# Search of thresholds in six rounds of 32, one-hot rows of 32, and attention's reversed scans over padded rows

**Profiler page.** The page is one execution under the profiler, slowest core; times in us unless marked ns, Lnnn a source line. Parts: engine busy times, 40 slices in busy tenths (PEclk is TensorE's granted clock), DMA queues, the critical chain, the costliest instruction groups (busy, mean ns, idle before and its releaser), DMA issues.

```text
span 841.8 us, 17518 instructions
## 1 busy us (share of the span) xinstructions
PE 784.9 (93%) x6242; PEld 740.7 (88%) x6242; DVE 600.5 (71%) x1245; ACT 360.0 (43%) x783; POOL 312.3 (37%) x329
## 2 busy tenths in 40 slices
PE   5999996239999999999999999999999999999997
PEld 3888875138989999999999999999999999999997
DVE  6999997796697668765876687578767775873211
ACT  4888884013534333523451435234423443343332
POOL 6666662011555113512440354036303521352223
PEclk9999998569999999999999999999999999999999
DMA  8577761033213101210230022012201310131000
GB/s 301 205 252 253 250 215 48 0 128 125 77 51 104 53 0 61 93 51 0 79 108 19 16 93 97 0 50 78 78 0 50 103 53 0 50 103 54 1 1 29
DMA packets 22408, 70.03 MB, mean 83 GB/s; under 512 B 2912, under 2 KB 9312, under 8 KB 22368
## 3 DMA queue, kind: packets, MB, share of 16 engines
q1 hardware_dynamic: 19296, 60.06, 20.7%
q0 software_dynamic: 3072, 9.44, 3.3%
HBM read 60.05 MB, written 9.44 MB: 83 GB/s over the span
## 4 chain that ended last, share of the span: by engine, by line
PE 73%; DVE 6%; issue 1%; ACT 1%; POOL 1%; DMA 1%; DVEq 0%
PE ps L1106 70%; PE ps L1066 1%; DVE at_q L849 1%; PE ps L1097 1%; DMA raw<-in_w 1%; PE ps L1088 0%; DVE w_lo L965 0%; DVE at_q L946 0%; POOL out L752 0%; DVE room L905 0%; DVE slot_add L918 0%; ACT w_out_hi L770 0%; DVE gate L1018 0%; DVE cuts L853 0%; DVE upto L901 0%
## 5 line engine op out<-in xcount | busy, mean ns | idle before, releaser
L738 POOL TENSOR_TENSOR act_lo<-gate,act_hi 128x384 fp32r<-128x384 f32 x128 | 149.0, 1164 | 348.1 <-ACT act_hi L805 347.9
L805 ACT ACTIVATE act_hi<-gate 128x384 fp32r<-128x384 f32 x128 | 67.3, 526 | 165.5 <-DVE gate L1018 161.3
L1106 PE MATMUL ps<-yT_hi,w_in_hi 128*128 128x384 f32 x384 | 133.0, 346 | 0.8 <-DVE gate L1018 0.7
L1106 PE MATMUL ps<-w_out_hi,act_hi 128*128 128x384 f32 x384 | 130.6, 340 | 0.6 <-POOL act_lo L738 0.6
L1018 DVE SCALAR_TENSOR_TENSOR gate<-gate,ps 128x384 f32<-128x384 f32 x128 | 70.7, 552 | 84.9 <-ACT gate L801 82.0
L1106 PE MATMUL ps<-yT_hi,w_in_lo 128*128 128x384 f32 x384 | 130.0, 338 | 0.0
L1106 PE MATMUL ps<-yT_lo,w_in_hi 128*128 128x384 f32 x384 | 129.5, 337 | 0.0
L1106 PE MATMUL ps<-w_out_hi,act_lo 128*128 128x384 f32 x384 | 128.9, 336 | 0.0
L1106 PE MATMUL ps<-w_out_lo,act_hi 128*128 128x384 f32 x384 | 128.6, 335 | 0.0
L801 ACT ACTIVATE gate<-ps,three 128x384 f32<-128x384 f32 x128 | 73.4, 574 | 69.9 <-PE ps L1106 69.3
L789 ACT ACTIVATE act_hi<-ps 128x384 fp32r<-128x384 f32 x64 | 31.5, 492 | 144.9 <-PE ps L1106 144.9
(11 more groups left out here) (182 smaller groups left out, 1581.4 us busy)
## 6 DMA issues: line engine op xcount, KB each, us to landing
raw<-in_w SPq DMA_DIRECT2D x48, 512.0 KB, 3.3
attn_wrk<-in_wrk SPq DMA_DIRECT2D x24, 768.0 KB, 4.7
attn_v<-in_v SPq DMA_DIRECT2D x24, 192.0 KB, 4.8
x_rows<-attn_x SPq DMA_DIRECT2D x24, 192.0 KB, 1.9
raw<-in_w_in SPq DMA_DIRECT2D x6, 512.0 KB, 6.1
raw<-in_w_out SPq DMA_DIRECT2D x6, 512.0 KB, 3.8
rows<-x_rows,gather_ids POOLq DMA_INDIRECT x24, 3.1
out<-rows,scatter_ids POOLq DMA_INDIRECT x24, 2.6
```

What stands on the lines that cost most here:

```text
L738: pool.tensor_tensor(act[1][:, (H1 + g) % 3, :], gate[:, g % 2, :], act[0][:, (H1 + g) % 3, :].bitcast(F32), ALU.subtract).then_inc(g_lo, 1)
L805: act_.activation(act[0][:, (H1 + g) % 3, :], gate[:, g % 2, :], ACT.Copy).then_inc(act_hi, 1)
L1106: last = pe.matmul(out_, w, d, start=start and n == 0, stop=stop and n == len(passes) - 1)
```

**Old kernel.**

| | us |
|---|---|
| median of 3 runs (840.99 to 842.10) | 842.06 |
| the profiled execution, its own time | 843.57 |
| its span in the profile | 841.8 |
| TensorE busy | 784.9 |
| VectorE busy | 600.5 |
| ScalarE busy | 360.0 |
| GpSimd busy | 312.3 |
| VectorE busy of the 21 us from 42 to 63 us | 20.58 |
| TensorE busy of the same 21 us | 21.00 |
| TensorE busy of the 592 us from 250 to 842 us | 585.31 |

**Task.**

```python
# r, k, v, w: (4, 8, 768, 48), u: (8, 48)
for t in range(S):
    cur = np.einsum('bhd,bhe->bhde', u[None] * kt, vt)
    y[:, :, t] = np.einsum('bhd,bhde->bhe', rt, state + cur)
    state = wt[:, :, :, None] * state + np.einsum('bhd,bhe->bhde', kt, vt)
# x: (3072, 384), 8 experts, cap = 384
order = np.argsort(-(x @ w_gate).flatten())
for idx in order:                      # best pair of token and expert first
    tok, e = idx // E, idx % E
    if assigned[tok] >= 0 or counts[e] >= cap: continue
    assigned[tok] = e; counts[e] += 1
for e in range(E):
    out[mask_e] = np.maximum(x[mask_e] @ w1[e], 0.0) @ w2[e]    # 384 -> 1024 -> 384
h = x @ w_in                           # 384 -> 2048
y = (h * np.clip(h + 3.0, 0.0, 6.0) / 6.0) @ w_out
```

**Modification.** In attention the decays `w` are laid out in rows of 129 with a zero in front, the four reversed scans become two over the padded rows, whose starting values lie in a PSUM bank; the first step's `w` is loaded by a transfer of its own, the gate's matrix one step later, and at the end only the sum of the logits' parts stands before the last masking. In the search 64 thresholds become 32, 5 rounds 6, and a weight load takes four tiles; VectorE adds up the four parts of the count. The names are sent in one-hot rows of 32, again four tiles to a weight load, and VectorE joins the four parts. The rounds and the steps after them move to other places of the loop.

```diff
-        w, r, k = ([wrk[:, b, i] for b in range(B)] for i in range(3))
+        wrk = sb("wrk", [128, B, WF + 1 + 2 * PAIRS * PT])
+        w = [wrk[:, b, 0:WF + 1] for b in range(B)]
+        finish = ps[:, 7].rearrange("p a t -> p (a t)")
+        finish_at = finish[:, 0:(PAIRS - 1) * (PT + 1) + 1:PT + 1]
+        SCANS = [(finish[:, 0:3 * PT + 2], 3 * PT + 2, WF - 1), (finish[:, 3 * PT + 3:2 * PT + 3:-1], PT, PT)]
...
                     if n == 0:
+                        sp.dma_start(w[0], io["wrk"][0][:, 0:WF + 1]).then_inc(w_in, 16)
+                        sp.dma_start(wrk[:, 0, WF + 1:], io["wrk"][0][:, WF + 1:]).then_inc(wrk_in[0], 16)
                         sp.dma_start(u[:, :, :], io["u"]).then_inc(u_in, 16)
+                    else:
+                        sp.dma_start(wrk[:, b, :], io["wrk"][n]).then_inc(wrk_in[b], 16)
+                    if n == 1:
                         sp.dma_start(pick_gate[:, :, :], io["pick_gate"]).then_inc(gate_in, 16)
...
+                    dve.reciprocal(finish_at, faded[b][:, ::-1, PT]).then_inc(over_ready, 1)
...
-                    dve.reciprocal(grow[:, :, PT - 1], faded[b][:, :, PT]).then_inc(over_ready, 1)
-                    for a in range(PAIRS):
-                        last = dve.tensor_tensor_scan(grow[:, a, PT - 2::-1], w[b][:, a, PT - 1:0:-1], zero.to_broadcast([128, PT - 1]),
-                                                      grow[:, a, PT - 1:PT], ALU.mult, ALU.add)
+                    for ends_in, count, top in SCANS:
+                        last = dve.tensor_tensor_scan(grow[:, top:top - count:-1], w[b][:, top + 1:top + 1 - count:-1], ends_in, 0.0,
+                                                      ALU.mult, ALU.add)
...
                     if n == STEPS - 1:
-                        choose_first()
+                        add_parts(slice(0, SUMMED - 1))
...
-            choose_copied(slice(STEPS - 3, SUMMED))
+            choose_copied()
...
-J = 64
-ROUNDS = 5
+J = 32
+ROUNDS = 6
+SIDE = PT // J
-LOCATE_AT, NAME_AT, GATHER_AT, CHOOSE_AT, XT_AT = 4, 9, 9, 12, 16
+LOCATE_AT, NAME_AT, GATHER_AT, CHOOSE_AT, XT_AT = 5, 9, 9, 12, 16
...
-                link(dve.tensor_tensor(rest[:, :], need[J:2 * J, :], counts[r][J:2 * J, E:2 * E], ALU.subtract))
+                for s in range(1, SIDE):
+                    at, to = slice(s * J, (s + 1) * J), (s + 1) % SIDE * J
+                    link(dve.tensor_tensor(rest[to:to + J, :], (need if s == 1 else rest)[at, :],
+                                           counts[r][at, s * E:(s + 1) * E], ALU.subtract))
...
-                over_t = [128, TILES, ET]
+                over_t = [128, TILES, SIDE * ET]
...
             def take_ids(e):
-                link(dve.tensor_copy(ids_f[:, :], ids_ps[:, ET:2 * ET]))
-                dve.scalar_tensor_tensor(gather_ids[:, :], ids_ps[:, 0:ET], float(PT), ids_f[:, :], ALU.mult, ALU.add)
...
+                runs = [joined[s * J:(s + 1) * J, :, :].rearrange("p c r -> p (c r)") for s in range(SIDE)]
+                own = [ids_ps[s * J:(s + 1) * J, s * 2 * SIDE * ET:(s + 1) * 2 * SIDE * ET] for s in range(SIDE)]
+                link(dve.tensor_copy(runs[1], own[0]))
+                for s in range(1, SIDE):
+                    link(dve.tensor_tensor(runs[(s + 1) % SIDE], own[s], runs[s], ALU.add))
+                for s in range(SIDE):
+                    at = slice(s * ET, (s + 1) * ET)
+                    dve.scalar_tensor_tensor(gather_ids[s * J:(s + 1) * J, :], joined[0:J, 0, at], float(PT), joined[0:J, 1, at],
+                                             ALU.mult, ALU.add).then_inc(ids_ready, 1)
...
-                    if more and i % 2 == 1 and i < H1 - 1:
-                        r = i // 2
-                        find_full(e, r)
-                        narrow(e, r)
-                        cut(e, r + 1)
+                    if more and i % 2 == 1:
+                        find_full(e, i // 2)
+                    if more and i % 2 == 0 and i > 0:
+                        narrow(e, i // 2 - 1)
+                        cut(e, i // 2)
...
                     if g == 0:
-                        compare(halves[1])
-                    if g == 2:
+                        find_full(e, ROUNDS - 2)
+                    if g == 1:
+                        narrow(e, ROUNDS - 2)
+                        cut(e, ROUNDS - 1)
+                    if g == 3:
                         find_full(e, ROUNDS - 1)
-                    if g == 3:
+                    if g == 4:
                         narrow(e, ROUNDS - 1)
                         candidates(e)
...
-                for t in range(0, TILES, 2):
+                for t in range(0, TILES, SIDE):
...
-                for t in range(TILES):
-                    last = pe.matmul(ids_ps, at_q[:, t, :], names[:, t, :, :].rearrange("p c t -> p (c t)"),
+                for t in range(0, TILES, SIDE):
+                    last = pe.matmul(ids_ps, at_q[:, t:t + SIDE, :].rearrange("p t j -> p (t j)"),
+                                     names[:, t:t + SIDE, :, :].rearrange("p t c r -> p (t c r)"),
...
-                    if more and g == 2:
-                        count(e, ROUNDS - 1)
-                    if more and g == 3:
-                        find_any(e, ROUNDS - 1)
+                    if more and g in (1, 3):
+                        count(e, ROUNDS - 2 + g // 2)
+                    if more and g in (2, 4):
+                        find_any(e, ROUNDS - 3 + g // 2)
```

More of the change, by code:

```diff
@@ L91, in sem @@
             return ctx.enter_context(nc.semaphore("attn_" + name))
-        wrk = sb("wrk", [128, B, 3, PAIRS, PT])
-        w, r, k = ([wrk[:, b, i] for b in range(B)] for i in range(3))
+        wrk = sb("wrk", [128, B, WF + 1 + 2 * PAIRS * PT])
+        w = [wrk[:, b, 0:WF + 1] for b in range(B)]
+        r, k = ([wrk[:, b, WF + 1 + i * PAIRS * PT:WF + 1 + (i + 1) * PAIRS * PT].rearrange("p (a t) -> p a t", a=PAIRS)
+                 for b in range(B)] for i in range(2))
         v = sb("v", [PT, B, PAIRS, 2 * D])
@@ L97, in attention @@
         faded = [fade[:, b, :].rearrange("p (a t) -> p a t", a=PAIRS) for b in range(B)]
-        grow = sb("grow", [128, PAIRS, PT])
+        grow = sb("grow", [128, WF])
+        grown = grow[:, :].rearrange("p (a t) -> p a t", a=PAIRS)
         rt = sb("rt", [128, B, PAIRS, PT])
@@ L258, in choose_copied @@
                                        AX.X, ALU.add))
[L259 to L266, removed]
+            def choose_copied():
+                add_parts(slice(SUMMED - 1, SUMMED))
+                known = logits[:, 0:SUMMED, :].rearrange("p t e -> p (t e)")
+                link(dve.tensor_reduce(ends[:, 0:1], known, AX.X, ALU.max))
+                link(dve.tensor_reduce(ends[:, 1:2], known, AX.X, ALU.min))
                 link(dve.tensor_scalar(ends[:, 1:2], ends[:, 1:2], -1.0, None, ALU.mult))
+                choose_value(slice(0, SUMMED))
+                choose_expert(slice(0, SUMMED))
             link(dve.memset(ones2[:, :], 1.0))
+            link(dve.memset(signs[:, 0:1], 1.0))
+            link(dve.memset(signs[:, 1:2], -1.0))
             def step(stage):
@@ L273, in step @@
                     n, b, c = now
-                    dve.wait_ge(wrk_in[b], 16 * (c + 1))
+                    if n == 0:
+                        dve.wait_ge(w_in, 16)
+                    else:
+                        dve.wait_ge(wrk_in[b], 16 * (c + 1))
                     wait(dve, state_ready, n + 1)
                     for a in range(PAIRS):
-                        last = dve.tensor_tensor_scan(faded[b][:, a, 1:PT + 1], w[b][:, a, :], zero.to_broadcast([128, PT]), 1.0,
+                        last = dve.tensor_tensor_scan(faded[b][:, a, 1:PT + 1], w[b][:, a * (PT + 1) + 1:(a + 1) * (PT + 1)], zero.to_broadcast([128, PT]), 1.0,
                                                       ALU.mult, ALU.add)
@@ L291, in step @@
                     wait(dve, y_ready, n - B + 1)
-                    dve.tensor_tensor(kt[:, b], k[b], grow[:, :, :], ALU.mult).then_inc(kt_ready, 1)
+                    if n == 0:
+                        dve.wait_ge(wrk_in[b], 16)
+                    dve.tensor_tensor(kt[:, b], k[b], grown[:, :, 1:PT + 1], ALU.mult).then_inc(kt_ready, 1)
                 if prev := stage(1):
@@ L404, in pick @@
                 pe.wait_ge(xT_ready, n + 1)
+                if n == 0:
+                    pe.wait_ge(gate_in, 16)
                 pe.wait_ge(own_copied, min(n + 3, STEPS - B))
@@ L601, in experts @@
         rank, one_to_J, not_run, fill, limit = tables.rank, tables.one_to_J, tables.not_run, tables.fill, tables.limit
-        to_127, tile_no, part_no, from_p, ones = tables.to_127, tables.tile_no, tables.part_no, tables.from_p, tables.ones
+        to_J, tile_no, part_no, from_p, ones = tables.to_J, tables.tile_no, tables.part_no, tables.from_p, tables.ones
         restart, shares, slot, waiting = tables.restart, tables.shares, tables.slot, tables.waiting
```

(78 more changed lines are left out.)

43 lines of the change are left out of this document (19 added, 24 removed).

**Forecast.** VectorE was taken to bound attention, TensorE everything from 197 us on. Gains of 6.5 + 1.2 + 2.3 + 1.5 + 5 = 16.5 us, with one part usually absorbed, gave 827 us, range 821 to 834 us.

**After the run.** Run time stayed within half a per cent, up by 0.39%.

The change makes the kernel slightly slower: 844.92 us as median of 7 runs (843.66 to 846.21) against 841.51 us before (840.97 to 843.83, 7 runs), a ratio of 1.0039 with a 95% interval from 1.0026 to 1.0053. The forecast was 827 us, with a range of 821 to 834 us.

What follows compares the result with a forecast made beforehand.

Steps and rivals of the forecast that it cites:

- Attention: The attention steps, their start and their end: 6.5 us from scans, 1.2 us from start, 2.3 us from end.
- scans 6.5: Attention: two scans over the same elements cost about 1.2 us instead of four at 1.58; 24 steps give 6.5 us.
- start 1.2: Start of attention: the first scan waits behind a 768 KB load; a third of those bytes lands about 1.2 us earlier.
- end 2.3: End of attention: seven of eight expert-choice instructions move behind the last masking, bringing the tail forward about 2.3 us.
- such a cap: Attention: TensorE's small gap probably limits the scans' gain, up to 0.37 us a step, to near 0.27 us.
- First search and naming: First search gains nothing (six rounds of 3.1 us against five of 3.68); with names and next-expert comparisons, 1.5 us together.
- The comparisons for the next expert: Part of the 1.5 us for first search and naming: these comparisons save 0.9 us.
- Loop, TensorE's part: Expert loop: fewer matmuls for rounds and names save TensorE 0.85 us an expert, seven times, 6 us.
- Loop, VectorE's part: Expert loop: VectorE now waits for two counts among the gates, which may return 1 us of the gain.
- The named way to slower: Two counts delay gates, TensorE stalls 2 us an expert, and element-by-element PSUM reads leave scans no shorter: about 848 us.
- chance of slower: Whole kernel: chance 0.04 of slower, against 0.94 faster and 0.02 same.

**Why the prediction was wrong.**

The forecast was a gain of about 15 us; the kernel became 3.4 us slower (844.9 us against 841.5). The main cause is VectorE's work in the loop over the experts, not TensorE's. For each expert the second layer goes in 16 steps, gate 0 to gate 15; TensorE needs VectorE's part of each, and behind that part VectorE does a piece of the search for the next expert. With the sixth round the closing of the experts stands behind gate 5 instead of gate 4 (of gates 0 to 15), while the sending of names, the choice and the weight splits stay. VectorE then has one gate less for its longest run (closing, assigning, naming, choice), falls behind, and TensorE, which bounds the loop, waits for it. It is shown by one edit of one number: in two kernels that have the new search one round short and differ only in whether closing stands behind gate 4 or 5, the times were 834.5 and 843.1 us, and the time of an expert 80.84 and 82.28 us. TensorE's new waits in an expert of the slower one sum to 1.9 us, and the changed kernel has the same three waits, 1.8 us in all. A second cause costs about 4 us in the first expert (point 5).

Point by point, with what each was forecast to give:

1. *Attention: 10 us (scans 6.5, start 1.2, end 2.3).* With attention's part alone the kernel took 835.8 us, so it gives 5.9 us. Right in mechanism, too large. The scans fell from 1.58 to 1.27 us (1.2 was forecast), but a step only from 5.34 to about 5.2 us: TensorE's wait of 0.22 us disappears, and in one step of four VectorE waits for TensorE 0.17 us. The forecast had such a cap, but at 0.27 us a step; that TensorE is what sets it is read from these waits and not tested. With four scans again and the rest of attention's part kept, it was 839.4 us: the scans are worth 3.6 us. The first `w` came 1.76 us earlier, but the second step, which waits for its own load, started only 0.73 us earlier; 1.2 us was forecast. Start and end together gave 2.1 to 2.3 us instead of 3.5.
2. *First search and naming: 1.5 us.* From the first thresholds to the first row transposes it was 41.22 us before (188.59 - 147.37) and 41.28 us after (181.57 - 140.29), so nothing was won. A round takes 3.18 us and not 3.1, so six of them cost 0.7 us more than five of 3.68. The new names, added to attention's part, shortened this way by 0.6 us (41.17 to 40.61 us). The comparisons for the next expert, 0.9 us of the forecast, may partly show behind these transposes: from there to the first count of the loop it was 7.87 us before and 6.65 us after, a stretch in which two kernels with the same program up to there differ by 0.5 us.
3. *Loop, TensorE's part: 0.85 us an expert.* Right as far as it can be read. The names gave 80.60 - 80.17 = 0.43 us. A round on TensorE takes 6.67 us with its two groups of products (615.05 - 608.38) instead of 6.84 (615.53 - 608.69). With 36 matmuls at 15.76 / 90 = 0.175 us each, that is 0.37 us for the search instead of 0.54, so six cost 2.2 us and five cost 2.7. The sum, 0.9 us, would bring an expert to 79.7 us. No kernel reached that; it is an estimate from these rows.
4. *Loop, VectorE's part: a loss of 1 us in all.* This is the step that failed. The experts took 81.18 us instead of 79.7, a loss of 1.5 us each. It was forecast by the two counts that now stand among the gates; the edit of the closing's place from 4 to 5, which the diff shows in one line, was not priced. A sum of VectorE's work does not find it: that work became shorter by 13 us over the kernel. What counts is the work between two fixed gates. From gate 4 to gate 13, behind the choice, VectorE took 32.0 us before the change (638.61 to 670.60 us), already 3.6 us more than TensorE's pace of 18 matmuls a gate (9 x 3.15 us), and in these experts TensorE waited for no gate. After it VectorE took 33.4 us (638.05 to 671.45 us), 1.4 us more, which is nearly the whole loss. The extra time is one longer gate: the last narrowing and the candidates, 3.25 us from gate 4 to gate 5, are now inside these nine gates. The version with attention and names alone has there instead a gate of 1.70 us with nothing behind it, and takes 31.84 us for the nine. The two counts among the first gates did no harm: at gate 4 VectorE stands 43.8 us behind the row transposes, against 44.2 us before.
5. *First expert.* Not forecast at all: it took 87.98 us instead of 83.46, 4.5 us more. GpSimd splits `w_out` there in pieces of 2.4 us, and after the move of the rounds they fall on VectorE's comparisons: two of these take 3.20 us instead of 1.03. With only these splits moved to other products and gates, the first expert took 83.9 us and the kernel 840.9 us.
6. *The named way to slower, 848 us,* had TensorE stalling for VectorE, 2 us an expert, and scans no shorter: the right victim and nearly the size (1.5 us), but put down to the counts, and the scans did become shorter. That its total comes near the measured time is chance. A change that reorders the fullest stretch of the second busiest engine deserved a much larger chance of slower.

The changes of the medians, step by step: before 841.75, with attention's part 835.83, and with the names 832.82. With the search in rounds of 32 but one round short it was 834.48, with closing one gate later 843.14, and with the sixth round and its places 844.92 us. The parts that were meant to shorten the search lose the 12 us; attention and names win 8.9 us and make the fastest version.

What is open: in the changed kernel itself no run won back the 1.5 us an expert. Moving the run behind the closing one gate later as well, names, choice and weight splits together, recovered only 0.4 us. VectorE's nine gates then take 31.84 us again, but they end one gate nearer to the end of the expert, and TensorE waits 1.0 us for a low part there. Letting VectorE split its weights a gate after ScalarE recovered 0.6 us. With that edit and the splits of `w_out` moved, the changed kernel took 837.3 us, still 4.5 us more than with attention and names alone.

**What to carry to other kernels.**

Where an engine that isn't the bottleneck works on two things in program order, price a change by its work between two fixed points against the bottleneck's pace there, and not by its total. A deadline moved by one stage can cost more than all the instructions saved. Before trusting a gain, follow the chain of waits through the stretch in which that engine is fullest, and look at the first pass of a loop by itself, where other work runs beside it.

**What the runs showed of the hardware.**

VectorE's comparison of two operands in SBUF (0.56 us each, two in 1.03 us) did not run beside GpSimd's subtraction of two operands in SBUF. In the changed kernel's first expert, with GpSimd at work from 206.72 to 209.09 us, the two took 3.20 us; with two subtractions of GpSimd's, from 220.65 us for 1.02 us and from 221.62 us for 2.65 us, they took 3.92 us. An operation of VectorE's with one operand in PSUM kept its time while GpSimd subtracted (in the kernel before, GpSimd from 228.79 us for 2.37 us; VectorE's timeline):

```profile
229.93 0.56 DVE L1018 SCALAR_TENSOR_TENSOR gate<-gate,ps 128x384 f32<-128x384 f32 x1 [0.48 <-ACT gate L801]
```

The Trainium skill, in "SBUF — State Buffer", section "Who interferes with whom", says that a VectorE instruction with two SBUF inputs contends with a GpSimd instruction that reads SBUF, and calls the port pair that they share an exclusive lock. The trace agrees: of the two comparisons that began at 206.79 us, the second runs from 209.44 us in the chain, and it is the first that took 2.73 us, past GpSimd's end at 209.09 us.
